# The expert blocks of a mixture-of-experts kernel: activation rows turned by VectorE and quadrant loads instead of TensorE

**Trace summary.** The page is one execution under the profiler, slowest core; times in us unless marked ns, Lnnn a source line. Parts: engine busy times, 40 slices in busy tenths (PEclk is TensorE's granted clock), DMA queues, the critical chain, the costliest instruction groups (busy, mean ns, idle before and its releaser), DMA issues.

```text
span 1262.3 us, 23613 instructions
## 1 busy us (share of the span) xinstructions
PE 1232.8 (98%) x7378; PEld 1070.6 (85%) x7379; DVE 487.1 (39%) x900; ACT 491.4 (39%) x1068; POOL 366.9 (29%) x415
## 2 busy tenths in 40 slices
PE   8899999989999999999999999999999999999998
PEld 7777777778888888888888888899999999999997
DVE  7788887643051414232322170522131322213111
ACT  6788888524343333334333333312122121221211
POOL 4224442234354444444444464210010100100000
PEclk9999999999999999999999999999999999999999
DMA  4743332552334662424251411311010100100000
GB/s 102 212 100 85 91 88 50 206 176 57 110 106 130 211 223 68 150 75 154 70 165 51 133 50 46 97 28 49 1 51 25 51 25 0 50 25 0 25 1 25
DMA packets 102953, 106.06 MB, mean 84 GB/s; under 512 B 70666, under 2 KB 70816, under 8 KB 102876
## 3 DMA queue, kind: packets, MB, share of 16 engines
q1 hardware_dynamic: 85372, 68.56, 18.3%
q0 software_dynamic: 7280, 20.86, 5.9%
q10 hardware_dynamic: 10256, 16.06, 3.6%
HBM read 84.47 MB, written 22.81 MB: 85 GB/s over the span
## 4 chain that ended last, share of the span: by engine, by line
PE 84%; DVE 7%; issue 4%; DMA 2%; SPq 1%; ACT 1%; DVEq 0%; ACTq 0%; POOL 0%; POOLq 0%
PE PB L1722 10%; PE PB L1721 10%; PE PB L1720 10%; PE PD L1720 9%; PE PD L1722 9%; PE PD L1721 9%; PE PA L1722 4%; PE PA L1720 4%; PE PA L1721 4%; PE PC L1755 3%; PE PC L1551 2%; DVE probT L1157 2%; PE PA L1728 1%; PE PC L1721 1%; DVE Q L1147 1%
## 5 line engine op out<-in xcount | busy, mean ns | idle before, releaser
L1385 DVE CAST WX<-raw 128x1024 fp32r<-128x1024 f32 x56 | 55.2, 986 | 275.7 <-DMA raw<-in_moe_w 275.7
L829 POOL TENSOR_TENSOR hsTl<-hsT,hsTh 128x512 fp32r<-128x512 f32 x84 | 123.5, 1491 | 113.4 <-ACT hsT L1055 113.4
L1428 DVE TENSOR_TENSOR gv<-sig,PB 128x384 f32<-128x384 f32 x72 | 39.9, 554 | 298.9 <-PE PB L1722 298.7
L1720 PE MATMUL PB<-WX,xsTh 128*128 x344 | 137.5, 400 | 2.0 <-POOL xsTl L820 1.5
L1720 PE MATMUL PD<-WX,hsTh 128*128 x336 | 135.2, 402 | 0.0
L1722 PE MATMUL PB<-WX,xsTl 128*128 x344 | 134.8, 392 | 0.0
L1721 PE MATMUL PB<-WX,xsTh 128*128 x344 | 134.5, 391 | 0.0
L1722 PE MATMUL PD<-WX,hsTl 128*128 x336 | 131.6, 392 | 0.0
L1721 PE MATMUL PD<-WX,hsTh 128*128 x336 | 130.9, 390 | 0.0
L1093 ACT ACTIVATE sig<-PA 128x384 f32<-128x384 f32 x72 | 35.4, 492 | 187.0 <-PE PA L1722 187.0
L900 ACT ACTIVATE prob<-scores,nmax 128x128 f32<-128x128 f32 (+4 forms) x160 | 95.7, 598 | 22.8 <-DVE nmax L1178 19.4
(11 more groups left out here) (266 smaller groups left out, 2637.4 us busy)
## 6 DMA issues: line engine op xcount, KB each, us to landing
raw<-in_moe_w SPq DMA_DIRECT2D x28, 1024.0 KB, 5.6
y_d<-ys ACTq DMA_DIRECT2D x43, 256.0 KB, 3.2
out<-fin SPq DMA_DIRECT2D x18, 256.0 KB, 2.2
RT<-r_d SPq DMA_DIRECT2D x30, 144.0 KB, 2.9
qin<-in_q SPq DMA_DIRECT2D x32, 128.0 KB, 2.4
vin<-in_v SPq DMA_DIRECT2D x32, 128.0 KB, 2.3
raw<-in_moe_w ACTq DMA_DIRECT2D x4, 1024.0 KB, 11.3
x_d<-xtok SPq DMA_DIRECT2D x8, 512.0 KB, 3.3
```

Of the source, the lines that this page charges most:

```text
L829: nc.gpsimd.tensor_tensor(hsTl[:, cols], hsT[:, cols], hsTh[:, cols].bitcast(F32), ALU.subtract).then_inc(hTl_done, 1)
L1385: nc.vector.tensor_copy(high, source).then_inc(w_high, 1)
L1428: nc.vector.tensor_tensor(gv[:, :], sig[:, :], PB[:, 512 * (f % 2):512 * (f % 2) + GN], ALU.mult).then_inc(gv_done, 1)
L1720: pe.matmul(acc, hi, w_hi, start=first, stop=False)
```

**Starting point.**

| what (before) | value |
|---|---|
| median of 3 runs | 1266.21 us |
| span of the profiled execution | 1262.3 us |
| PE busy in the span | 1232.8 us, 98% |
| ACT, DVE, POOL busy in the span | 39%, 39%, 29% |
| first and last transpose of a block's rows start | 260.3 us, 769.9 us |
| all DMA over the span | 106.06 MB, mean 84 GB/s |
| one load of 1 MB of expert weights (SyncE's queue), from issue to landing | 5.6 us |
| gather of a block's 128 rows, from issue to landing | 3.4 us |
| store of a block's output (256 KB), from issue to landing | 3.2 us |
| VectorE's split of a weight chunk (128x1024) | 986 ns for the high half, 1468 ns for the low |
| granted TensorE clock | 0.999 of full speed |

**Reference program.**

```python
top2 = np.argpartition(-noisy_logits, 2, axis=1)[:, :2]
...
for e in range(E):
    for k in range(2):
        mask = top2[:, k] == e
        h = np.maximum(x[mask] @ w1[e], 0.0)              # w1[e]: 512 x 1024
        out[mask] += top2_w[mask, k, None] * (h @ w2[e])  # w2[e]: 1024 x 512
```

**Patch.** TensorE turns nothing in the blocks any more, but for blocks 0 and 1. All 43 gathers are made into a ring of 8 tiles and stored to DRAM in sorted order (`sorted_d`). ScalarE's queue then loads a block in four quadrants of 32 partitions each (`load_x`), and VectorE turns it in 32x32 squares, which completes the transpose. The hidden rows are turned by VectorE out of PSUM (`turn_h`), stored to DRAM (`store_h`), and come back in four quadrant loads (`load_h`) already turned. ReLU, the high half (ScalarE) and the low half (VectorE) are made from that. The output product of block i runs behind the hidden product of block i+2. The expert weights are loaded in the matching row order, by quadrants. GpSimd now splits them (chunks of 128x1024), and the feed-forward's gate and value weights too. GpSimd first makes gathers 0 to 9, then the split of expert 1, then gathers 10 to 42, then the split of expert 2 and on; SyncE stores the gathered rows and only then loads expert 2's weights.

The diff, cut to its core:

```diff
--- before.py
+++ after.py
@@ -556,19 +599,20 @@
             sp.wait_ge(zeroed, 1)
             load_v(0, 0)
 
-            parts = ((w1, 0, DC, F, w1_loaded), (w2, W1C, FC, DM, w2_loaded))
-
-            def load_expert(e, slot, parts):
-
-
-                for dram, c0, chunks, width, loaded in parts:
-                    for z in range(2):
-                        part = slice(chunks // 2 * z, chunks // 2 * (z + 1))
-                        sp.dma_start(raw[slot][:, c0 + width * part.start:c0 + width * part.stop]
-                                     .rearrange("p (c f) -> p c f", f=width),
-                                     dram[e].rearrange("(c p) f -> p c f", p=P)[:, part, :]).then_inc(loaded[slot], 16)
-                        if e:
-                            sp.wait_ge(loaded[slot], 32 * (e // 2) + 16 * (z + 1))
+            parts = ((w1q, 0, W1C, F, w1_loaded), (w2q, W1C, W1C + W2C, DM, w2_loaded))
+
+            def load_quads(e, part, quads):
+
+                dram, c0, c1, width, loaded = part
+                for q_ in quads:
+                    sp.dma_start(raw[e % 2][32 * q_:32 * q_ + 32, c0:c1].rearrange("p (c f) -> p c f", f=width),
+                                 dram[e, q_]).then_inc(loaded[e % 2], 16)
+                sp.wait_ge(loaded[e % 2], 16 * (QUADS * (e // 2) + quads[-1] + 1))
+
+            def store_rows(j):
+
+                sp.wait_ge(gathered[j % RING], 16 * (j // RING + 1))
+                sp.dma_start(sorted_d[P * j:P * j + P, :], ring[j % RING][:, :]).then_inc(row_put[j % RING], 16)
 
             def store_r(pr):
 
...
-            sp.wait_ge(xs_loaded, 32)
-            load_expert(1, 1, parts)
+            for j in range(2, 6):
+                store_rows(j)
+            load_quads(1, parts[0], (0, 1))
+            store_rows(6)
+            store_rows(7)
+            load_quads(1, parts[0], (2, 3))
+            store_rows(8)
+            store_rows(9)
+            load_quads(1, parts[1], (0, 1))
+            load_quads(1, parts[1], (2, 3))
 
...
+            for j in range(AHEAD, BLOCKS):
+                store_rows(j)
             sp.wait_ge(tab_stored, 16 * 2 * B)
             sp.dma_start(mix[:, :, :], tab_d.rearrange("(t p) e -> p t e", p=P)).then_inc(tab_loaded, 16)
 
             for e in range(2, E):
-                n = sp.value_load(blocks_upto[0:1, e - 2:e - 1], min_val=0, max_val=BLOCKS)
+                n = sp.value_load(blocks_upto[0:1, e - 2:e - 1], min_val=1, max_val=BLOCKS)
+                sp.wait_ge(h_made, n)
+                for quads in ((0, 1), (2, 3)):
+                    load_quads(e, parts[0], quads)
                 sp.wait_ge(y_made, n + 1)
-
-                sp.wait_ge(w_split, W_CHUNKS * (e - 1))
-                load_expert(e, e % 2, parts)
+                for quads in ((0, 1), (2, 3)):
+                    load_quads(e, parts[1], quads)
                 if e == 3:
 
+                    for j in range(BLOCKS - RING, BLOCKS):
+                        sp.wait_ge(*put_at(j))
                     for n, (tile, dram) in enumerate(((raw_g, f_gate), (raw_v, f_val))):
                         for c_ in range(DC):
                             sp.dma_start(tile[:, c_, :], dram[P * c_:P * c_ + P, :]).then_inc(ff_loaded, 16)
                             sp.wait_ge(ff_loaded, 16 * (DC * n + c_ + 1))
...
-                    pool.sem_inc(pool_passed, 1)
-                    nc.gpsimd.tensor_copy(idx_now[:, :], idx[:, bass.ds(i, 1)]).then_inc(idx_set, 1)
-                    pool.wait_ge(idx_set, i - 2)
-                    rows = idx_now[:, 0:1]
...
-
-                pool.wait_ge(xs_copied, 2 * i + 1)
-                pool.sem_inc(pool_passed, 1)
-                nc.gpsimd.tensor_tensor(xsTl[:, :], xsT[:, :], xsTh[:, :].bitcast(F32), ALU.subtract
-                                        ).then_inc(xsl_done, 1)
-
-            def hidden_low(i):
-
-                for n in range(PARTS):
-                    cols = slice(F // PARTS * n, F // PARTS * (n + 1))
-                    pool.wait_ge(hT_copied, 2 * PARTS * i + 2 * n + 2)
-                    pool.sem_inc(pool_passed, 1)
-                    nc.gpsimd.tensor_tensor(hsTl[:, cols], hsT[:, cols], hsTh[:, cols].bitcast(F32), ALU.subtract
-                                            ).then_inc(hTl_done, 1)
-
-            gather(0)
-            gather(1)
-            rows_low(1)
-            gather(2)
-            hidden_low(0)
-            with pool.Fori(1, BLOCKS - 2) as i_:
-                rows_low(i_ + 1)
-                gather(i_ + 2)
-                hidden_low(i_)
-            rows_low(BLOCKS - 1)
-            hidden_low(BLOCKS - 2)
-
+                    out=ring[j % RING][:, :], out_offset=None, in_=x_d[:, :],
+                    in_offset=bass.IndirectOffsetOnAxis(ap=idx[:, j:j + 1], axis=0),
+                ).then_inc(gathered[j % RING], 16)
+
+            def told_sorted(j):
+
+                pool.wait_ge(*put_at(j))
+                pool.sem_inc(x_sorted, 1)
+
+            def split_expert(e):
+
+                slot = e % 2
+                for n in range(W_CHUNKS):
+                    cols = slice(W_CHUNK * n, W_CHUNK * (n + 1))
+                    source, high, low = raw[slot][:, cols], WX[:, slot, 0, cols], WX[:, slot, 1, cols]
+                    pool.wait_ge((w1_loaded if n < W1_CHUNKS else w2_loaded)[slot], 16 * QUADS * (e // 2 + 1))
+                    nc.gpsimd.tensor_copy(high, source).then_inc(w_high, 1)
+                    pool.wait_ge(w_high, 16 + W_CHUNKS * (e - 1) + n + 1)
+                    nc.gpsimd.tensor_tensor(low, source, high.bitcast(F32), ALU.subtract).then_inc(w_split, 1)
+
+            for j in range(RING):
+                gather(j)
+            told_sorted(2)
+            told_sorted(3)
+            for j in range(RING, AHEAD):
+                pool.wait_ge(xs_turned, j - RING + 1)
+                gather(j)
+            for j in range(4, RING):
+                told_sorted(j)
+            split_expert(1)
+            for j in range(AHEAD, BLOCKS):
+                if j >= 2 * RING:
+                    told_sorted(j - RING)
+                gather(j)
+            for j in range(BLOCKS - RING, BLOCKS):
+                told_sorted(j)
+            for e in range(2, E):
+                split_expert(e)
+
+            pool.wait_ge(routed, 1)
+            n = pool.value_load(blocks_upto[0:1, E - 2:E - 1], min_val=1, max_val=BLOCKS)
+            pool.wait_ge(ff_loaded, 16 * 2 * DC)
+            pool.wait_ge(y_made, n + 1)
+            pool.sem_inc(pool_passed, 1)
+            n = 0
+            for source, high, low in ((raw_g, WGh, WGl), (raw_v, WVh, WVl)):
+                for c_ in range(DC):
+                    nc.gpsimd.tensor_copy(high[:, c_, :], source[:, c_, :]).then_inc(ff_high, 1)
+                    n += 1
+                    pool.wait_ge(ff_high, n)
+                    nc.gpsimd.tensor_tensor(low[:, c_, :], source[:, c_, :], high[:, c_, :].bitcast(F32), ALU.subtract
+                                            ).then_inc(ff_split, 1)
 
             pool.wait_ge(tab_loaded, 16)
             nc.gpsimd.tensor_copy(place[:, :, :], mix[:, :, 0:2]).then_inc(place_set, 1)
...
-                act.wait_ge(xs_turned, i + 1)
-                nc.scalar.activation(xsTh[:, :], PA[:, 0:512], ACT.Copy).then_inc(xs_copied, 1)
+
+                act.wait_ge(xq_turned, i - 1)
+
+                act.wait_ge(h_made, 1 if isinstance(i, int) and i == 2 else i)
+                nc.scalar.activation(in_chunks(xsTh), x_chunks(xTraw), ACT.Copy).then_inc(xs_copied, 1)
+
+            def store_h(i):
+
+                act.wait_ge(h_turned, i + 1)
+                act.dma_start(hidden_d.rearrange("(i p) n -> i p n", p=P)[i], hq[:, :]).then_inc(h_put, 16)
+
+            def load_h(i):
+
+                act.wait_ge(h_put, 16 * (i + 1))
+
+                at_least(act, hTl_done, PARTS * i)
+                for q_ in range(QUADS):
+                    act.dma_start(hTraw[32 * q_:32 * q_ + 32, :].rearrange("p (a n) -> p a n", a=QUADS),
+                                  hidden_d.rearrange("(i a p) n -> i p a n", a=QUADS, p=32)
+                                  [i, :, :, F // QUADS * q_:F // QUADS * (q_ + 1)]).then_inc(hT_loaded, 16)
+
+            def hidden_high(i, tile=hsTh):
+
+                act.wait_ge(hT_loaded, 16 * QUADS * (i + 1))
+
                 if isinstance(i, int) and i == 0:
-                    return
-                nc.scalar.activation(xsT[:, :], PA[:, 0:512], ACT.Copy).then_inc(xs_copied, 1)
-
-            def block_hidden(i):
-                act.wait_ge(h_made, i + 1)
-                nc.scalar.activation(hs[:, :], PB[:, :], ACT.Relu).then_inc(h_copied, 1)
-
-            def last_turned():
-                act.wait_ge(h_turned, BLOCKS)
+                    act.wait_ge(h_made, 2)
+                elif isinstance(i, int) and i == BLOCKS - 2:
+                    act.wait_ge(h_made, BLOCKS)
+                elif isinstance(i, int) and i == BLOCKS - 1:
```

(258 more changed lines are left out.)

52 lines of the change are left out of this document (17 added, 35 removed).

**Outcome.** New time over old: 1.056, so slower.

The changed kernel took 1335.63 us (median of 4 runs, 1332.9 to 1341.13) against 1266.17 us for the kernel before: the ratio is 1.056 (95% interval 1.053 to 1.058). It is 69.5 us slower. The profiled executions differ by a little more, 1339.2 against 1262.3 us, so 76.9 us are to be found in the two traces.

The account below looks back on a forecast made before the run. The prediction took TensorE to bound the blocks. From 1266 us it took 62 for transposes and added 8 at the start, 38 for expert 2's weights and 2 at the end: 1252 us, range 1222 to 1284.

Parts of the forecast that it names:

- no steady wait: In the blocks, VectorE's turning and the DRAM trip fit in the two-block lag, roughly 20 us; only about 8 us at the start.
- GpSimd's 34 us per expert in 54: Splitting eight weight chunks of about 4.2 us takes GpSimd 34 us per expert, within 54 us, so later experts fit.
- The block time: Taking the transposes off TensorE saves 1.5 us in each of about 42 blocks: 10.8 us a block, about -62 us.
- The wait for expert 2's weights: Behind gathers, loading and splitting, the first product is ready about 410 us, wanted near 372: one stall of about 38 us.
- The blocks beside the gathers: 33 gathers with stores, 0.5 MB each beside the blocks' traffic, take 2 us each, ending near 381 us.
- The ends: About 8 us at the start for block 2's gather, store and load, and about 2 us more at the end.

**Why the prediction was wrong.**

The forecast was 1252 us, 14 us faster; measured was 1335.63 us, 69.5 us slower.

- **The main cause** is a lock between two engines. VectorE's subtractions that make the activations' low halves read two tiles in SBUF, and they wait for GpSimd operations that read SBUF, now the splits of all weights into high and low halves. Four subtractions of 0.42 us stretched to 10 us, and TensorE, which needs the result by the end of one hidden product (half a block, 5.4 us), stood still. With nothing changed but the second operand of these subtractions, read from PSUM (so that the low halves hold other values), the kernel took 1288.42 us, 47.2 us less than 1335.63 and so two thirds of the 69.5 us. With GpSimd's splits for six of the experts replaced by memsets, which read nothing (so that these weights are left out), the longest of 104 subtractions with both inputs in SBUF took 0.43 us, against 2.65 beside the splits in the same stretch; 38 of the 104 ran beside a memset.
- **The step that failed** was that VectorE's work and the trip through DRAM lie beside the matmuls, with "no steady wait" of TensorE. It added each engine's own durations and found room: VectorE's few us of work per block, GpSimd's 34 us per expert in 54. Undisturbed, both would have fitted (VectorE some 4.3 us a block; a chunk took GpSimd 1.17 + 2.43 = 3.6 us for a forecast 4.2). What it put at nothing, without a reason, is that the two engines exclude each other, and that a short operation waits for the rest of a long one: TensorE waited 51.9 us in all for the hidden rows' low half, and 3.8 with the operand in PSUM. In the kernel before the same collisions happened (GpSimd's subtraction of 128x512 took 1.29 us in the median and up to 2.79, VectorE's low half of a chunk 1.23 and up to 2.32; no operation of these two groups that ran clear of the other engine's casts and subtractions took over 1.30), but TensorE had nothing to wait for there. The longest values of those groups would have been the warning; their means, 1.49 and 1.45 us (the table of the kernel before has 1468 ns for the second, the trace 1453), hid it. The Trainium skill, "SBUF — State Buffer", section "SBUF: two separate sides", states this lock, for a VectorE operation with two SBUF inputs against a GpSimd operation that reads SBUF. The traces agree on both conditions: one input in PSUM, at most 0.42 us; GpSimd only writing, at most 0.43 us.
- **The block time** was forecast at 10.8 us and is 10.88 us where nothing waits; the saving of 1.41 us a block for a forecast 1.5 is real. With the operand in PSUM blocks 21 to 41 all took it.
- **The wait for expert 2's weights** was foreseen, by the right mechanism, with its terms off. Expert 1's split ended at 325.1 us (forecast 312). The gathers were issued 1.81 us apart on average (33 issues in 325.3 to 383.2; forecast 2), and the last one landed at 390.7 us (forecast 381), so two misses partly cancelled. The load of the first product took 18.6 us (392.8 to 411.4) for a forecast 12, so its first block began at 426.4 us (forecast 410). TensorE waited 14.2 us for it and not 38, since it came there late itself; once the lock was out of the way the same wait was 26.2 us. Nor did it come only once: without the lock TensorE also waited 8.7 us for expert 4's weights, which were loaded behind the feed-forward's eight loads. With those moved behind expert 5's, that block fell from 22.5 to 10.9 us.
- **The blocks beside the gathers** were counted as undisturbed. The DMA engines were full there (share 1.04, 348 GB/s, before 0.37 and 119), the store of a block's hidden rows took 10.8 us in place of a priced 3.3, and blocks 6 to 9 took 11.5 to 17 us. With the PSUM operand blocks 6 to 9 still took 14.3, 16.0, 16.8 and 14.6 us, together 18 us over four of 10.88; this part is not the lock. In that trace the way from a slow store to TensorE leads over ScalarE: a store of hidden rows took 12.3 us to land, ScalarE stood in wait for it and then issued eight loads (4.2 us) before it copied the next rows, which had lain ready for 5.5 us, and TensorE waited 5.7 us. This is read from the trace; no run took it away.
- **The ends** were forecast at 8 and 2 us. The 8 were for block 2's gather, store and load, and there TensorE waited 5.6 us. Not foreseen were 6.9 us up to block 0's hidden rows, of which 5.2 arose in attention: eight quadrant loads of expert 0's weights in ScalarE's queue kept it from its copies, TensorE waited 3.6 us for one and the clock fell to 0.77 in 34 to 56 us. The end cost 13.6 us: one more output product stands behind the last hidden one (5.4 us), and the feed-forward took 6.8 us longer, of which two gaps of TensorE's queue near 1101 and 1104 us (1.9 and 2.4 us, and the slow clock behind) are most.

What is left after the lock, 22.8 us over the kernel before, is thus the late weights, the blocks beside the gathers and the two ends (39.6, 18 and 20 us in the trace with the PSUM operand, and some 4 us in other blocks), against a saving of 59 us. Moving expert 2's split ahead of the last 19 gathers only moved the wait on (1343.93 us with the lock, 1295.50 us without), and moving the feed-forward's loads behind expert 5's moved a smaller one to expert 6's (1285.45 us, a gain that isn't shown). Whether spacing the gathers through the blocks, one per block, would bring the kernel under 1266 us wasn't tried.

**What to carry to other kernels.**

Before work is moved to GpSimd, look at which VectorE operations lie on the path of a block: those with two SBUF inputs can each wait for a whole GpSimd operation that reads SBUF, so count operations and not only their time, and keep one operand in PSUM where that is possible. Read the longest duration of a group beside its median; a maximum of several times the median in a group off the path is a cost that appears as soon as the group stands on it. A transfer that a lag of two blocks hides at 3.3 us may not be hidden once everything else is fetched at the same time: look then at what the issuing engine has standing behind the wait for it.

**What the runs showed of the hardware.**

- A VectorE subtraction with both inputs in SBUF (128x256, 0.42 us) took up to 3.7 us beside GpSimd casts and subtractions. It never took over 0.43 us with one input in PSUM (168 operations, 76 of them beside a cast or subtraction), nor in the stretch where GpSimd made memsets (104 operations, 38 of them beside one). VectorE's 32x32 turning from SBUF to SBUF stayed at 0.70 to 0.71 us beside the same splits (16 of 41 operations).
- After 14 of the 15 waits of TensorE of 2.7 us and more in the blocks the matmuls ran at the slow pace for 2.7 to 6.1 us (three matmuls of 512 columns in 1.28 us, else in 0.68; the granted clock was 0.50 in 780.3 to 784.3 us, behind one of them), so that the wait of 5.5 us that began at 774.8 us cost some 7.5 us (an estimate from these figures).
- The two gaps of TensorE in the feed-forward (1.88 and 2.42 us) are put down to nothing but the issue; 4 packets of the instruction queue (0.07 MB) fell in 1085 to 1140 us. Gaps of 1.8 to 2.1 and of 2.1 to 2.7 us, some 3 us apart, stand at that place of the feed-forward in the traces of all five variants too, and none in the kernel before. The cause stays open.
